# A fused attention and two-layer kernel: softmax moved into the rounds, lo parts of four weight pieces formed by TensorE, x asked for first

**Trace summary.** One profiled execution on the slowest core, in us unless ns is written; L12 is line 12 of the kernel. 1 busy time (PEld: TensorE's weight loads), 2 busy tenths in 40 slices (PEclk: granted clock), 3 DMA queues, 4 the chain that ended last, 5 costly groups with the idle time before them and its releaser, 6 DMA issues.

```text
span 1157.1 us, 25156 instructions
## 1 busy us (share of the span) xinstructions
PE 1119.3 (97%) x9746; PEld 948.8 (82%) x9746; DVE 723.8 (63%) x826; ACT 628.1 (54%) x657; POOL 37.1 (3%) x28
## 2 busy tenths in 40 slices
PE   3988999999999999999999999999999999999997
PEld 2767888888888888888888888888888888887885
DVE  7958476584756758466684756658475675745432
ACT  3765554655456465545646555564654656464553
POOL 0550000000000000000000000000000000000000
PEclk9999999999999999999999999999999999999999
DMA  7320100101011010100101010010100101000001
GB/s 215 110 76 1 49 14 10 43 8 48 14 40 21 7 42 13 48 14 12 44 7 45 14 48 14 9 43 10 48 14 18 41 7 43 14 14 15 1 8 22
DMA packets 79809, 36.44 MB, mean 31 GB/s; under 512 B 61358, under 2 KB 76462, under 8 KB 79660
## 3 DMA queue, kind: packets, MB, share of 16 engines
q1 hardware_dynamic: 77822, 35.27, 11.8%
q10 hardware_dynamic: 1966, 0.88, 0.4%
HBM read 24.30 MB, written 6.29 MB: 26 GB/s over the span
## 4 chain that ended last, share of the span: by engine, by line
PE 91%; DVE 5%; ACT 2%; issue 1%; DMA 1%; ACTq 0%; DVEq 0%
PE hidden L764 38%; PE acc L775 19%; PE acc L783 19%; PE acc L779 10%; PE hidden L768 5%; DVE g_lo L594 1%; DVE attn L311 1%; DVE term L283 1%; ACT first L464 1%; ACT gate L473 1%; DMA window<-x 1%; DVE probs L564 0%; DVE stat L563 0%; ACT g_hi L469 0%; DVE g_hi L592 0%
## 5 line engine op out<-in xcount | busy, mean ns | idle before, releaser
L764 PE MATMUL hidden<-xin,win 64*128 64x512 f32 x4064 | 663.8, 387 | 6.8 <-ACT first L464 4.7
L775 PE MATMUL acc<-g_hi,wout 64*128 64x512 f32 x2032 | 545.4, 388 | 4.7 <-DVE g_lo L594 3.7
L764 PEld LDWEIGHTS hidden<-xin,win 64*128 64x128 f32 x4064 | 482.9, 184 | 76.1 <-ACT first L464 5.9
L594 DVE TENSOR_TENSOR g_lo<-gate,g_hi 128x1024 fp32r<-128x1024 f32 x256 | 317.3, 1240 | 236.7 <-ACT g_hi L480 228.4
L775 PEld LDWEIGHTS acc<-g_hi,wout 64*128 64x128 f32 x2032 | 374.2, 185 | 41.9 <-DVE g_lo L594 6.5
L783 PE MATMUL acc<-g_lo,wout 64*128 64x512 f32 x1016 | 312.8, 388 | 0.0
L783 PE MATMUL acc<-g_hi,wout 64*128 64x512 f32 x1016 | 312.6, 387 | 0.0
L779 PE MATMUL acc<-g_lo,wout 64*128 64x512 f32 x1016 | 312.2, 387 | 0.0
L464 ACT ACTIVATE first<-hidden 128x1024 f32<-128x1024 f32 x128 | 131.4, 1026 | 226.8 <-PE hidden L764 223.6
L476 ACT ACTIVATE gate<-hidden 128x1024 f32<-128x1024 f32 x128 | 131.2, 1025 | 215.6 <-PE hidden L764 215.3
L779 PEld LDWEIGHTS acc<-g_lo,wout 64*128 64x128 f32 x1016 | 187.5, 185 | 17.1
(11 more groups left out here) (69 smaller groups left out, 314.7 us busy)
## 6 DMA issues: line engine op xcount, KB each, us to landing
window<-x SPq DMA_DIRECT2D x14, 960.0 KB, 4.8
out<-work SPq DMA_DIRECT2D x372, 16.0 KB, 1.4
raw<-term SPq DMA_DIRECT2D x336, 16.0 KB, 1.8
work<-moe_w_out SPq DMA_DIRECT2D x8, 384.0 KB, 3.4
work<-moe_w_in SPq DMA_DIRECT2D x4, 512.0 KB, 6.0
work<-moe_w_in SPq DMA_DIRECT2D x8, 256.0 KB, 4.1
probs<-weight_gen SPq DMA_DIRECT2D x1, 1568.0 KB, 12.0
window<-x ACTq DMA_DIRECT2D x1, 384.0 KB, 3.8
```

The lines of the kernel that those rows point to most:

```text
L594: nc.vector.tensor_tensor(g_lo[:, s.k, :], gate[:, s.k, :], g_hi[:, s.k, :], ALU.subtract).then_inc(g_ready, 1)
L764: return nc.tensor.matmul(hidden[:, s.k, chunk, :], w[rows, wi, odd if chunk else even], xt[rows, xi, :], start=start, stop=stop)
L775: return nc.tensor.matmul(acc[b.acc][:, 0, :], wo[rows, 2 * b.j + c, wcols], g_hi[rows, b.k, c * N:(c + 1) * N], start=start, stop=False)
```

**Timings so far.**

- median of 3 runs: 1159.24 us (1158.89 to 1159.46)
- the profiled execution: 1158.92 us, span 1157.1 us
- PE busy: 1119.3 us, 97%
- PEld busy: 948.8 us
- DVE busy: 723.8 us
- ACT busy: 628.1 us
- POOL busy: 37.1 us
- mean granted TensorE clock: 0.994 of full

**Reference program.**

```python
def _attn_ref(x, weight_gen):                 # x [2, 4096, 192], weight_gen [2, 4096, 8, 7]
    w = softmax(weight_gen, axis=-1)          # over 7 taps, max subtracted, sum + 1e-9
    x_pad = zeros of 6 tokens ahead of x
    out[b, s, h, :] = sum over k of w[b, s, h, k] * x_pad[b, s + k, h, :]     # 8 heads of 24
def _moe_ref(x, w_in, w_out):  h = x @ w_in; r = max(h, 0); return (r * r) @ w_out
def _moe2_ref(x, w_in, w_out): h = x @ w_in; return (h / (1 + exp(-1.702 h))) @ w_out
out = _moe2_ref(_moe_ref(attn))               # 8192 tokens, 192 -> 2048 -> 192, twice
```

**Patch.**

- Softmax. The four blocks are gone. Group i + 2 has its softmax_start at the beginning of round i, exps(i + 2) on ScalarE behind the round's first pair, and quotients(i + 2) on VectorE before its second pair. Since Exp and the GELU activation use different tables on ScalarE, a one-column GELU activation stands behind the round's fourth pair, the last before the GELU pairs. The one ahead of the rounds is gone.
- Lo parts. For pieces 0 to 3 TensorE computes ident x raw - ident x hi into PSUM (lo_product, fp32 and fp32r), and ScalarE evicts it (evict_piece_lo). Pieces 4 to 13 are VectorE's, 14 and 15 GpSimd's. The ten warm-up matmuls are gone. HI_AFTER and LO_BEFORE, and where attention(1) stands, are written anew.
- g_hi by Square on ScalarE only for pairs 0 to 5 (BY_SQUARE), in place of 0 to 7.
- SyncE waits until all five transfers of x (group 0 and halos) are done before it asks for piece 0.

```diff
 Step = namedtuple("Step", "what g n k j layer x acc after")
 PAIRS = 8
 FIRST_N = 12
-WARM = 10
+BY_SQUARE = 6
 QUAD = 32
 ATTENTION_AT = {1: (0, 2), 2: (2, 4), 3: (4, 6), 4: (6, 9), 5: (9, 12), 6: (12, 13)}
 TURN_AT = 6
...
         first = sb("first", [P, 2, 2 * N])
         gate = sb("gate", [P, 2, 2 * N])
         probs = sb("probs", [P, T * LOGITS])
-        stat = sb("stat", [P, (T - 2 * TG) // 4 * H])
+        stat = sb("stat", [P, TG * H])
         window = sb("window", [P, 2 * TG + PAD, D])
         attn = sb("attn", [P, TG, D])
         raw = sb("raw", [P, 2, N])
         term = sb("term", [P, 2, TG, D])
         work = sb("work", [P, 4, 2 * N])
         ident = sb("ident", [P, P])
-        warm = sb("warm", [P, 1])
+        minus = sb("minus", [P, P], F32R)
+        table = sb("table", [P, 1])
+        turnstile = sb("turnstile", [P, 1])
+        sums_of = sb("sums_of", [P, TG * H])
         upper = raw[0:HALF, 0, :]
         rest = raw[0:HALF, 1, :]
...
                   ("rest", RELU2, 1), ("out", RELU2, 1), ("out", RELU2, 2), ("out", RELU2, 3),
                   ("in", GELU, 0), ("rest", GELU, 0), ("in", GELU, 1), ("rest", GELU, 1)]
         pieces += [("out", GELU, q) for q in range(4)]
-        BY_POOL = tuple(range(5, 16))
-        HI_AFTER = {0: (4,), 1: (5,), 2: (6,), 3: (7,), 4: (8,), 5: (9,), 6: (10,), 7: (11,), 8: (12, 13),
-                    9: (14,), 10: (15,)}
-        LO_BEFORE = {0: (2,), 1: (3, 4)}
-        BLOCK_T = [(0, TG), (TG, 2 * TG)] + [(t, t + (T - 8) // 4) for t in range(8, T, (T - 8) // 4)]
-        SOFTMAX_AFTER = {7: 2, 8: 3, 9: 4, 10: 5}
-        ATTENTION_1_BEFORE = {0: (0, 1), 1: (1, 2), 2: (2, 5), 3: (5, 8), 4: (8, 11), 5: (11, 13)}
+        BY_PE = (0, 1, 2, 3)
+        BY_POOL = (14, 15)
+        HI_AFTER = {0: (4,), 1: (5,), 2: (6,), 3: (7,), 5: (8,), 6: (9,), 7: (10,), 8: (11, 12), 9: (13, 14),
+                    10: (15,)}
+        LO_BEFORE = {1: (4,), 2: (5,), 3: (6,), 4: (7,), 7: (8,), 8: (9, 10), 9: (11, 12), 10: (13,)}
+        ATTENTION_1_BEFORE = {0: (0, 2), 1: (2, 3), 2: (3, 5), 3: (5, 7), 4: (7, 9), 5: (9, 12), 6: (12, 13)}
         def lo_ops(q):
-            return 2 if pieces[q][0] == "rest" else 1
+            return 2 if pieces[q][0] == "rest" or q in BY_PE and pieces[q][0] == "out" else 1
         def piece_split(eng, q):
-            for mine, done in ((True, piece_lo_pool), (False, piece_lo)):
-                count = sum(lo_ops(r) for r in range(q + 1) if (r in BY_POOL) == mine)
+            others = [r for r in range(len(pieces)) if r not in BY_PE + BY_POOL]
+            for mine, done in ((BY_PE, piece_lo_act), (BY_POOL, piece_lo_pool), (others, piece_lo)):
+                count = sum(lo_ops(r) for r in mine if r <= q)
                 if count:
                     eng.wait_ge(done, count)
...
             eng.tensor_tensor(win[layer][:, W_LO, cols], raw, win[layer][:, W_HI, cols],
                               ALU.subtract).then_inc(done, 1)
+        def piece_sum(q):
+            if q == 2:
+                return acc[GELU]
+            return hidden[:, q % 2, :, :]
+        def columns_in_bank(q):
+            return 2 * D if pieces[q][0] == "out" else N
+        def evict_piece_lo(q):
+            kind, layer, part = pieces[q]
+            banks = piece_sum(q)
+            if kind == "in":
+                dst = win[layer][:, W_LO, 1024 * part:1024 * part + 1024].rearrange("p (b n) -> p b n", b=2)
+                nc.scalar.activation(dst, banks, ACT.Copy).then_inc(piece_lo_act, 1)
+            elif kind == "rest":
+                both = banks.rearrange("p b (j c n) -> p b j c n", c=2, n=P)
+                for c, rows in enumerate((slice(0, HALF), slice(HALF, P))):
+                    dst = tail[layer][rows, 4 * part:4 * part + 4, :].rearrange("p (b j) n -> p b j n", b=2)
+                    nc.scalar.activation(dst, both[rows, :, :, c, :], ACT.Copy).then_inc(piece_lo_act, 1)
+            else:
+                chunks = banks[:, :, 0:2 * D].rearrange("p b (c d) -> p b c d", c=2)
+                w = wout[layer][:, 4 * part:4 * part + 4, :].rearrange("p (b c) d -> p b c d", b=2)
+                nc.scalar.activation(w[:, :, :, 2 * P:2 * D], chunks[:, :, :, 0:P],
+                                     ACT.Copy).then_inc(piece_lo_act, 1)
+                nc.scalar.activation(w[:, :, :, D:2 * P], chunks[:, :, :, P:D], ACT.Copy).then_inc(piece_lo_act, 1)
         def attention_mul(eng, g, k, dst, row0, t0, t1):
             w = probs[:, bass.ds(g * (TG * LOGITS), TG * LOGITS)]
...
                         dst = dst.rearrange("g p t d -> (g p) t d")
                     eng.dma_start(dst, src.rearrange("p (t d) -> p t d", t=TG)).then_inc(out_done, 16)
-        def block_of(b):
-            t0, t1 = BLOCK_T[b]
-            return probs[:, t0 * LOGITS:t1 * LOGITS].rearrange("p (h k) -> p h k", k=K)
+        def logits_of(g):
+            e = probs[:, bass.ds(g * (TG * LOGITS), TG * LOGITS)]
+            return e.rearrange("p (h k) -> p h k", k=K)
         def in_layer(s):
             return s.g * PAIRS + s.j + 1
...
                     sp.dma_start(piece_raw(q)[HALF * r:HALF * r + HALF, :],
                                  w_ins[layer][P:D, cols]).then_inc(piece_in[q % 4], 16)
+            sp.wait_ge(halo_in, 16 * 5)
             for q in range(2):
                 load_piece(q)
             sp.dma_start(probs[:, TG * LOGITS:2 * TG * LOGITS],
...
             pool.wait_ge(consts, 1)
             nc.gpsimd.affine_select(out=ident[:], in_=ident[:], compare_op=ALU.not_equal, fill=1.0,
                                     base=0, pattern=[[-1, P]], channel_multiplier=1).then_inc(consts, 1)
+            pool.wait_ge(consts, 2)
+            nc.gpsimd.tensor_scalar_mul(minus[:], ident[:], -1.0).then_inc(consts, 1)
             def lo_piece(q):
                 pool.wait_ge(piece_hi, q + 1)
...
                 piece_arrived(act, q)
                 split_piece_hi(q).then_inc(piece_hi, 1)
-            def exps(b):
-                act.wait_ge(centred, b + 1)
-                nc.scalar.activation(block_of(b), block_of(b), ACT.Exp).then_inc(exped, 1)
+            def exps(g):
+                act.wait_ge(centred, g + 1)
+                nc.scalar.activation(logits_of(g), logits_of(g), ACT.Exp).then_inc(exped, 1)
             def do_pair(s, opened):
                 older = not opened or s.n >= 2
...
                 if s.layer == RELU2:
                     nc.scalar.activation(first[:, s.k, :], hidden_of(s), ACT.Relu).then_inc(hidden_taken, 1)
                     act.wait_ge(hidden_taken, s.n + 1)
-                    if opened and s.g == 0:
+                    if opened and s.n < BY_SQUARE:
                         if older:
                             act.wait_ge(g_used, s.n - 1)
                         nc.scalar.activation(g_hi[:, s.k, :], first[:, s.k, :],
...
             for p0, p1 in HALOS[2:]:
                 load_halo(act, p0, p1)
             exps(0)
-            for q in range(4):
+            act.wait_ge(consts, 3)
+            for q in BY_PE:
                 hi_piece(q)
-            act.wait_ge(consts, 2)
+                if q:
+                    act.wait_ge(piece_summed, q)
+                    evict_piece_lo(q - 1)
+            act.wait_ge(piece_summed, 4)
+            evict_piece_lo(3)
             for s in opening():
                 do(s, opened=True)
                 if s.what == "xT" and s.g == 0:
...
                 if s.what == "pair":
                     for q in HI_AFTER.get(s.n, ()):
                         hi_piece(q)
-                    if s.n in SOFTMAX_AFTER:
-                        exps(SOFTMAX_AFTER[s.n])
-            nc.scalar.activation(warm[:, :], ident[:, 0:1], ACT.Gelu_apprx_sigmoid).then_inc(warmed, 1)
-            act.wait_ge(warmed, 1)
             with act.Fori(0, ROUNDS) as i:
-                for s in a_round(i):
+                for p, s in enumerate(a_round(i)):
                     do(s)
+                    if p == 0:
+                        exps(i + 2)
+                    if p == 3:
+                        nc.scalar.activation(table[:, :], ident[:, 0:1], ACT.Gelu_apprx_sigmoid).then_inc(table_in, 1)
+                        act.wait_ge(table_in, i + 1)
             for s in closing(ROUNDS):
                 do(s)
             act.wait_ge(out_turned, GROUPS)
...
         @block.vector
         def _(dve):
-            steps = [0]
-            def waited(instruction):
-                steps[0] += 1
-                instruction.then_inc(dve_step, 1)
-                dve.wait_ge(dve_step, steps[0])
-            def heads(b):
-                return stat[:, 0:(BLOCK_T[b][1] - BLOCK_T[b][0]) * H]
-            def spread(b):
-                n = (BLOCK_T[b][1] - BLOCK_T[b][0]) * H
-                return stat[:, 0:n].unsqueeze(2).to_broadcast([P, n, K])
-            def softmax_start(b):
-                dve.wait_ge(logits_in[min(b, 2)], 16)
```

(60 more changed lines are left out.)

6 lines of the change are left out of this document (4 added, 2 removed).

**Effect.** Faster: a run takes 1.5% less time than it did.

| | median | range | ratio to before, 95% interval |
|---|---|---|---|
| before | 1159.11 us | 1158.89 to 1159.46 | |
| changed | 1141.72 us | 1141.28 to 1142.24 | 0.985, 0.9833 to 0.9867 |

The changed kernel is 17.4 us faster; 1143.0 was forecast, with 1139.5 to 1150. Its profiled execution took 1141.39 us, with a span of 1139.6.

The account below looks back on a forecast made before the run. TensorE was taken to bound all after 99.86 us, so only the opening could gain: pair 14 starts at 83.9, 16.0 us earlier, and 1158.9 - 16.0 = 1142.9, so 1143 us, range 1139.5 to 1150.

Parts of the forecast that it names:

- The loop at pairs 7 to 10: Opening: softmax blocks chain VectorE and ScalarE, so a pair takes 6.86 us, 2.55 over TensorE's pace, four times; it goes.
- GpSimd beside VectorE in pairs 2 to 6: Opening: GpSimd's subtractions stretch VectorE's work, a 0.96 us multiplication to 2.05; with only pieces 14 and 15 there, nothing stretches.
- VectorE's sequence from g_lo(0) to the end of attention(1): Opening, before pair 6: g_lo, lo pieces and eleven attention steps together take 21.3 us, from 29.1 to 50.4.
- B(7): Start of pair 7's eight first matmuls on TensorE, forecast at 51.3 us, with 0.9 us for x_product(1) included.
- The head: Start of the kernel until x is split: x_product(0) at 20.15 us, x1_ready at 24.3 for 24.77, 0.5 us gained.
- fp32 products at 0.85 us: TensorE's lo parts of pieces 0 to 3: each 512-column fp32 product takes 0.85 us, between 0.23 and 1.84.
- Rival B: Head: fp32 products cost the scaled 1.84 us, end near 26.8, x1_ready near 30.5, 6 us later; 1149 us, chance 0.14.
- The wait for x before piece 0: Head: x lands at 7.2 us, attention(0) ends at 19.1; x's gain at its start is taken by the lo parts.
- The half clock: Opening: three stretches at 1.2 GHz before, 1.6 us each, behind TensorE's waiting; one and a half remain, 2.4 us.
- B(14): Start of pair 14's eight first matmuls on TensorE, 99.86 us before; forecast 81.5, or 83.9 with slowed clock.
- The rounds: 14 rounds: softmax and two 1.28 us table loads fit ScalarE's 2.19 us gap before Relu and 2.8 us slack; cost nothing.
- all after 99.86: Rounds and closing, 1057.2 us, last by TensorE's work alone and keep their length.

Follow-up runs that it names:

- warm_first: The changed kernel with 14 small matmuls by ident on TensorE ahead of its lo products; 1140.92 us, ratio to before 0.9842.
- detour_1: The changed kernel with one more switch of ScalarE's table to GELU and back behind each round's exponential; 1142.4 us, ratio to before 0.986.
- pool_back: The changed kernel with the lo parts of pieces 5 to 15 on GpSimd again, VectorE keeping piece 4; 1146.34 us, ratio to before 0.9879.
- detour_2: The changed kernel with two more switches of ScalarE's table to GELU and back behind each round's exponential; 1174.12 us, ratio to before 1.0122.
- before_longer_code: The kernel before with 16 more small matmuls (32 instructions) early on TensorE, where it was idle; 1158.09 us, ratio to before 0.9984.
- blocks_back: The changed kernel with the four softmax blocks after pairs 7 to 10 as before; 1152.06 us, ratio to before 0.9932.

**Why the prediction was right.**

- **The loop at pairs 7 to 10**, 10.2 us in the forecast: 10.2 alone, about 9.5 when put back, and 10.7 of opening in either pair of profiles, which includes the half clock behind the loop. Right in mechanism and place, and in size as far as loop and clock can be told apart.
- **GpSimd beside VectorE in pairs 2 to 6.** The stretch is gone with GpSimd's work and comes back with it, and costs 3 to 4 us. VectorE's sequence from g_lo(0) to the end of attention(1), 21.3 us in the forecast, ran from 30.42 to about 52.1, 21.7. Right. That B(7) came at 53.0 for 51.3 is these 0.4 us and the 1.3 of the head.
- **The head** was mis-sized. The term that failed is fp32 products at 0.85 us from the first on: the first two and part of the third ran at about twice that, since TensorE came from idleness (warm_first: 1.13 us for the first instead of 2.04), and x_product(0) and x1_ready came 1.8 and 1.3 us later than forecast, though 0.5 us had been set aside for it. Rival B had the doubled price for all eight; it held for these alone. The wait for x before piece 0, which the forecast set off against the lo parts, is a loss of some 0.9 us, because the products and not attention(0) end last. The chain shows 0.86 us for a later product. The Trainium skill ("FP8 and Floating Point Precision", TensorE Precision Notes) states four passes for true FP32, by which the forecast's estimate was 0.88, so the trace agrees for these and not for the first ones.
- **The half clock**, 2.4 us in the forecast: none in one profile, about 2 us in another. The forecast tied it to times in which TensorE mostly waited; the kernel before was busy for 2.2 of 4 us at 22 to 26 us and fell, the changed one for 2.3 and fell only in one profile of two. That the profiled execution had none offset the head, and that is luck: B(14) at 83.35 for 83.9 forecast.
- **The rounds** at nothing: right, and detour_1 shows how much room there was. Only the first round loses 0.8 us. Its chain runs through VectorE's attention steps, back to back from 88 to 105 us, and the transfers behind them. Quotients' new place alone is not the cause: pool_back has it and loses nothing. The loss goes with how early the rounds begin: 0.4 to 1.3 us in every profile whose B(14) is before 91 us (detour_2 aside), none in the four whose B(14) is at 93 or later (before, before_longer_code, blocks_back, pool_back). The place of the table load was wrong: it lies ahead of the first Relu. The price was right (1.28 us). The Trainium skill ("ScalarE: Activation LUTs", What ACT_TABLE_LOAD costs) has 2.66 us with the drain, which is not what this trace shows.
- **Not in the forecast at all**: 1.8 us behind the loop over the rounds, which go with what was added at the start of TensorE's program. The forecast took all after 99.86 as TensorE's own work; the kernel before had 1.5 us of `issue` in it, at 1056.62. With it the sum is 16.5 - 0.8 + 1.8 = 17.5. That the forecast came within 1.3 us is luck in part: the opening without the clock (B(14) at 81.5 in the forecast) and the first round came out 2.7 us worse than laid out, the half clock and the hole 4.2 us better.

**What to carry to other kernels.**

Read the chain for a loop that visits several engines within one period, and take its excess over the bound engine's period times its count as the price: it was right within a tenth of its size here, alone and on top of other changes (the half clock that came and went with it is in that figure). Work moved into a loop bound by another engine was free up to gap plus slack (1.8 and 2.2 us here), and cost its excess times the count, with some 0.3 us for each stop of TensorE, from there on. Before a transfer is asked for first, see which chain ends last once it has landed: here x came 0.7 us sooner, piece 0 came 1.2 us later, and the weights were what counted.

**What the runs showed of the hardware.**

- TensorE's first instructions after idleness took twice their time (2.04 us for 1.13) in a stretch whose granted clock reads 1.00 (10 to 14 us). The clock column didn't show it; only the durations did.
- The same kernel had half clock for seven us in one execution and none in another, after the same 2.3 of 4 us of work on TensorE.
- A stop of TensorE in a steady round cost more than the wait itself: 0.40 us for a wait of 0.24, and 2.2 us a round for three waits of 1.4 in sum.
- Four table loads in a row, each with a one-column activation behind it, took 1.5 us each in detour_2 (439.21, 440.73, 442.25 and 443.76).
- TensorE stood 1.5 us behind the end of a loop with nothing to wait for, and 32 more instructions at the start of its program removed it. Where it comes from was not shown.
- The load of Exp's table stood a pair ahead of the exponential, at the head of the loop's body (490.30, the exponential at 494.57).
